# Rounding remainders of the weights made by TensorE and ScalarE, and the coupled steps written out, in a gated linear attention with two feed-forward layers

## The chip, the cores and the metric

One core of one Trainium2 chip runs the kernel; the other cores are not used. The metric is the device time of one execution in microseconds (us). The kernel before was run three times: the median is 862.19 us, the runs lie between 858.65 and 862.41 us.

## The reference, cut to what matters

```
B, H, S, D = 4, 8, 768, 48
mag = sqrt(a_re**2 + a_im**2); scale = min(mag, 0.999) / (mag + 1e-6)
for t in range(S):                          # a complex decay, per channel of the key
    S_re, S_im = ar*S_re - ai*S_im + outer(k_t, v_t), ar*S_im + ai*S_re
    y[t] = q_t @ S_re
x = y as [3072 tokens, 384]
h = x @ w_in                                # [384, 2048]
g = maximum(h, 0) + alpha * minimum(h, 0)
x2 = g @ w_out                              # [2048, 384]
# then: tokens with x2 @ w_skip > 0 go to the best of 8 experts (by x2 @ w_gate):
# out = x2 + gate * (relu(x2 @ w1[e]) @ w2[e]); the others are copied
```

All inputs are float32.

## The kernel before, in words

**Two blocks.** The first, `phase1`, does the attention and the first feed-forward layer (called the mlp here). The second, `phase2`, builds a routing table and runs the experts slot by slot (a slot is 128 tokens of one expert). Instructions of every engine, and the DMA issues of SyncE (SP), stand in an order that is written out by hand; semaphores hold them back.

**Halves and chunks.** The 3072 tokens are cut into 8 halves of 384 tokens (two halves are a batch), and each half into 3 chunks of 128. Step h does the attention of half h, the mlp of half h-1, and ahead of both the decays of half h+1 (sizes, inverse, running products: `square_gates` to `inverse`). `first_step` has no mlp: it does the attention of half 0, the decays of halves 0 and 1, and prepares the weights of the mlp. Then come steps 1 to 6 in a loop of three turns with two steps each, step 7 (without decays ahead), and the mlp of half 7 alone.

**Attention of a chunk.** VectorE (DVE) makes the decayed q and k (`decay`, L1273) once the inverse products are there (`step_inverse`, `inverse`, `scale_k`). Ten DMAs (`move_qk`, five for each part r, L350) lay them out by head in `kq`. TensorE (PE) turns k (`turn_k`, L560), makes the scores (`scores`, L551); DVE masks them (`mask_scores`, L1281); PE makes y from the values (`values`, L579) and from the state carried in (`carried_values`, L589), and k times v (`outer`, L602). ScalarE (ACT) copies y out (`high_y`, L843), DVE makes its remainder (`low_y`, L1288) and six DMAs (`move_y`, L365) lay y out as `xT`. `add_state`, `scale_state` (L855), `next_state` (L1310) and the four DMAs of `move_state` (L373) bring the state to the next chunk. There is one `kq`, and `move_qk` of a chunk waits until y of the chunk before is done.

**The mlp.** Every factor is split into a part of reduced precision (F32R, "hi") and the remainder ("lo"), and three products are made of them. The hidden width is cut into 16 tiles f. `up(n, f)` is 9 matmuls of 384 columns (L616), then ACT makes the bent part (`bend_h`, L861), DVE g (`join_g`, L1316), ACT its high part (`high_g`, L867), DVE the remainder (`low_g`, L1321), and `down(n, f)` is 9 matmuls of 394 columns (L626). `up(n, f)` waits for g of tile f-2, since the two `mlp_ps` banks alternate. `take_x2` (L880, L882) copies the result out, `store_x2` (L384, L385) writes it to memory.

**Weights.** `w_out` comes in 16 pieces and `w_in` in 6. ACT makes the high part (`high_pack`, L1004; `split_w_in`, L1009) and DVE the remainder (`low_pack`, L1502; `low_w_in`, L1508). `gate_columns` (L703) on PE multiplies the turned pieces of `w_out` with the gate's columns. The staging buffers are rings, three deep for `w_out` and two deep for `w_in` (whose ring lies in the second buffer of the decays), so a load waits until a remainder is made. PE waits for all remainders before step 1.

**Sign.** Column f of the hidden layer has `bend = 1 - alpha`, and `side` is its sign. In the kernel before, the rows of `w_out` are multiplied with `side`.

**Routing.** DVE builds, in three groups of 8 tiles, a mark of the slot (L2085), a mark of the row in the slot (L2087) and the entries (L2090); PE sums them to the table (L1889); DVE reads the table (L2110 to L2116); then the first gather goes out.

The two lines that make the remainders of the weights, and the sign in g:

```
dve.scalar_tensor_tensor(out=w_out_v[1][:, f, :], in0=whole_stage[f % DEPTH], scalar=side[:, f:f + 1],
                         in1=w_out_v[0][:, f, :].bitcast(F32), op0=ALU.mult, op1=ALU.subtract)   # low_pack
dve.tensor_tensor(w_in_v[1][...], wi_stage[n % 2], w_in_v[0][...].bitcast(F32), ALU.subtract)    # low_w_in
dve.tensor_tensor(g_parts[:, f % 4, 1, :], g[:, f % 3, :], g_parts[:, f % 4, 0, :].bitcast(F32),
                  ALU.subtract)                                                                  # low_g
```

## Time and profile before

| | |
|---|---|
| median of 3 runs (lowest, highest) | 862.19 us (858.65, 862.41) |
| time of the profiled execution | 858.82 us |
| its span, first to last instruction | 857.1 us |
| `first_step`, until the first `up` starts | 125.4 us |
| steps 1 to 6 | 433.3 us |
| step 7 | 67.4 us |
| mlp of half 7 alone | 50.8 us |
| routing | 30.7 us |
| experts | 149.5 us |

The stages follow each other, and their sum is the span. Within a stage the engines run side by side; PE is the busiest engine in the steps. Of the profiled execution's 858.82 us, 1.7 us lie outside the span.

### The profile page before, as it was taken

Reading aid. Unit: us, or ns where it says so; the run is one execution under the profiler, and the core shown is the slowest. Engines: PE = TensorE matmul, PEld = TensorE weight load, DVE = VectorE, ACT = ScalarE, POOL = GpSimd, SP = SyncE. Lnnn points to the kernel's source line nnn. Section 1 sums busy time; section 2 is a strip of 40 time slices with the busy share of each in tenths; the row PEclk is TensorE's granted clock in tenths of the full one; section 3 lists DMA queues with packets and bytes.
Section 4 is the critical chain, followed back from the end, with each engine's and each line's share of the span. In section 5 each row is a group of like instructions: output and inputs, shape, how many; then the busy total and the mean of one; then the engine's idle time right before and its main releaser. Section 6 shows DMA issues by size and latency. Waiting matters only on the chain. (4 is left out here: it accounts for less than half of the span.)

```text
span 857.1 us, 16221 instructions
## 1 busy us (share of the span) xinstructions
PE 719.2 (84%) x5454; PEld 695.8 (81%) x5454; DVE 610.4 (71%) x1252; ACT 480.6 (56%) x932; POOL 53.0 (6%) x57
## 2 busy tenths in 40 slices
PE   3334449998998999899899999999999639899996
PEld 3234349998998999889799898999999629899896
DVE  4996978997996898899699889964423373344443
ACT  7479169369649847936964993753432313233330
POOL 1000000000000000000000000000000113222222
PEclk9999679999999999999999999999999859899999
DMA  7643444344343433533533343244510276814200
GB/s 234 221 126 88 119 125 101 92 119 137 106 131 94 130 73 117 154 92 109 148 91 107 102 152 78 60 144 119 184 58 1 94 266 245 303 60 170 95 26 20
DMA packets 82443, 104.80 MB, mean 122 GB/s; under 512 B 15991, under 2 KB 68385, under 8 KB 82337
## 3 DMA queue, kind: packets, MB, share of 16 engines
q1 hardware_dynamic: 80544, 99.69, 38.9%
q0 software_dynamic: 1792, 3.76, 1.4%
q8 instruction: 59, 0.97, 0.5%
q14 instruction: 48, 0.39, 0.1%
HBM read 61.04 MB, written 12.19 MB: 85 GB/s over the span
## 5 line engine op out<-in xcount | busy, mean ns | idle before, releaser
L616 PE MATMUL mlp_ps<-xT,w_in_hi 128*128 128x384 f32 x768 | 203.1, 346 | 24.3 <-DVE g L1316 14.6
L626 PE MATMUL out_ps<-w_out_hi,g_parts 128*128 128x394 f32 x768 | 215.6, 346 | 0.0
L616 PEld LDWEIGHTS mlp_ps<-xT,w_in_hi 128*128 128x128 f32 x768 | 137.7, 190 | 32.6 <-DVE g L1316 21.4
L626 PEld LDWEIGHTS out_ps<-w_out_hi,g_parts 128*128 128x128 f32 x768 | 141.7, 188 | 0.8
L626 PE MATMUL out_ps<-w_out_lo,g_parts 128*128 128x394 f32 x384 | 131.0, 341 | 0.0
L616 PE MATMUL mlp_ps<-xT,w_in_lo 128*128 128x384 f32 x384 | 130.3, 339 | 0.0
L861 ACT ACTIVATE bent<-mlp_ps,bend_size 128x384 f32<-128x384 f32 x128 | 73.6, 575 | 90.7 <-PE mlp_ps L616 90.6
L1316 DVE SCALAR_TENSOR_TENSOR g<-mlp_ps,slope_side,bent 128x384 f32<-128x384 f32 x128 | 78.1, 611 | 57.7 <-ACT bent L861 57.4
L867 ACT ACTIVATE g_parts<-g 128x384 fp32r<-128x384 f32 x128 | 65.5, 518 | 39.4 <-DVE g L1316 35.4
L1321 DVE TENSOR_TENSOR g_parts<-g,g_parts 128x384 fp32r<-128x384 f32 x128 | 70.2, 550 | 14.5 <-ACT g_parts L867 14.4
L1982 ACT ACTIVATE hT<-mlp_ps 128x256 fp32r<-128x256 f32 x52 | 20.0, 384 | 98.6 <-PE mlp_ps L1918 98.6
L616 PEld LDWEIGHTS mlp_ps<-xT,w_in_lo 128*128 128x128 f32 x384 | 72.8, 190 | 0.0
L626 PEld LDWEIGHTS out_ps<-w_out_lo,g_parts 128*128 128x128 f32 x384 | 72.3, 188 | 0.0
L1918 PE MATMUL mlp_ps<-xT_e,w_sb 128*128 128x128 f32 x480 | 58.4, 284 | 8.0 <-issue 8.0
L1918 PEld LDWEIGHTS mlp_ps<-xT_e,w_sb 128*128 128x128 f32 x480 | 57.4, 199 | 9.5 <-issue 9.5
L2136 DVE SCALAR_TENSOR_TENSOR hT<-mlp_ps,hT 128x256 fp32r<-128x256 f32 x52 | 22.1, 424 | 60.1 <-ACT hT L1982 60.1
L855 ACT ACTIVATE s_t<-s_in,f_pair 112x96 f32<-112x96 f32 x192 | 55.0, 365 | 5.2 <-DVE s_in L1300 4.2
L1932 PE MATMUL out_ps<-w_hi,hT 128*128 128x384 f32 x208 | 56.6, 343 | 0.0
L703 PE MATMUL mlp_ps<-wgs,g 128*128 128x10 f32 x96 | 22.2, 367 | 38.0 <-DMA g<-in_w_pack 38.0
L551 PE MATMUL att_ps<-kq 112*128 112x128 f32 x384 | 52.9, 288 | 0.0
L703 PEld LDWEIGHTS mlp_ps<-wgs,g 128*128 128x128 f32 x96 | 21.4, 328 | 38.7 <-DMA g<-in_w_pack 28.1
L551 PEld LDWEIGHTS att_ps<-kq 112*128 112x128 f32 x384 | 50.5, 205 | 0.0
(157 smaller groups left out, 1208.0 us busy)
## 6 DMA issues: line engine op xcount, KB each, us to landing
kq<-qk_dec SPq DMA_DIRECT2D x96, 144.0 KB, 3.0
arena<-in_a SPq DMA_DIRECT2D x24, 384.0 KB, 4.2
arena<-in_qk SPq DMA_DIRECT2D x24, 384.0 KB, 4.7
w_sb<-in_w SPq DMA_DIRECT2D x6, 1536.0 KB, 7.5
w_raw<-in_w SPq DMA_DIRECT2D x6, 1536.0 KB, 12.2
xT<-y_parts SPq DMA_DIRECT2D x48, 144.0 KB, 2.7
arena<-in_w SPq DMA_DIRECT2D x4, 1536.0 KB, 9.2
v_nat<-in_v SPq DMA_DIRECT2D x24, 192.0 KB, 4.6
```

What stands on the lines that cost most here:

```text
L551: last = pe.matmul(ps[:, n * CH:(n + 1) * CH], kq[:, slot, 1, :], kq[:, slot, 0, :], start=True, stop=True)
L616: last = pe.matmul(ps[:, 0:HT], w_in_v[s][:, kk, f * P:(f + 1) * P], xT[n.p][:, kk, m, :], start=(kk == 0 and j == 0), stop=(kk == KT - 1 ...
L626: last = pe.matmul(out_ps[i][:, 0:DL], g_parts[:, f % 4, s, i * P:(i + 1) * P], w_out_v[m][:, f, :], start=(f == 0 and j == 0), stop=(f == ...
L703: last = pe.matmul(mlp_ps[f % 2][:, 0:GATE_COLS], turned_stage[f % DEPTH][:, kk * P:(kk + 1) * P], wgs[:, kk, :], start=(kk == 0), stop=(k ...
L855: last = act.activation(s_t[:, r, :, pair_, :], s_in[:, :, pair_, :], ACT.Copy, scale=f_pair[:, h.p, pair_, c, r:r + 1])
L861: act.activation(bent[:, f % 2, :], mlp_ps[f % 2][:, 0:HT], ACT.Relu, scale=bend_size[:, f:f + 1]).then_inc(bent_made, 1)
L867: act.activation(g_parts[:, f % 4, 0, :], g[:, f % 3, :], ACT.Copy).then_inc(g_hi, 1)
L1316: dve.scalar_tensor_tensor(out=g[:, f % 3, :], in0=mlp_ps[f % 2][:, 0:HT], scalar=slope_side[:, f:f + 1], in1=bent[:, f % 2, :], op0=ALU.m ...
L1321: dve.tensor_tensor(g_parts[:, f % 4, 1, :], g[:, f % 3, :], g_parts[:, f % 4, 0, :].bitcast(F32), ALU.subtract).then_inc(g_lo, 1)
L1918: last = pe.matmul(mlp_ps[g % 2][:, (f % 2) * P:(f % 2 + 1) * P], w1_v[p][:, kk, f * P:(f + 1) * P], xT[:, kk, :], start=(kk == 0), stop=( ...
L1932: last = pe.matmul(out_ps[0][:, 0:DM], hT[:, a, f, :], w2_v[p][b][:, f, :], start=(f == 0 and j == 0), stop=(f == NFE - 1 and j == 2))
L2136: dve.scalar_tensor_tensor(out=hT[:, 1, 2 * g:2 * g + 2, :].rearrange("p f t -> p (f t)"), in0=mlp_ps[g % 2][:, 0:2 * P], scalar=0.0, in1= ...
```

## The change

**Remainders of the weights.** ACT copies the high part with the factor -1.0 instead of `side`. PE adds the staged piece and this negated high part, both multiplied with the identity in float32, in a bank of `out_ps`; ACT copies the sum out with the factor -1.0. `w_in` is handled in 12 parts of 512 columns, `w_out` in 16 of 394. DVE's 22 instructions for it go away.

**Sign.** `side` is negated, and it is applied in the split of g: `high_g` copies with the scale `side`, and `low_g` becomes a scalar_tensor_tensor.

**Second buffer for `kq`.** The q and k of chunk 1 of half 0 go to `kq_too` (it lies in `g_parts`, which the mlp does not use yet). `qk_moved` becomes two semaphores, one for each part r, and `decay(h, c, r)` waits for its own.

**ACT issues DMAs.** In half 0, `move_qk(first, c, 1)` of all three chunks and the second half of `move_y(first, 2)` stand in ACT's queue instead of SP's.

**Orders.** `first_step` becomes `first_steps`, which covers step 1 too: packs 4 to 15 of `w_out` come during the attention of half 0 and the start of step 1, and PE no longer waits for all weights ahead of step 1 (`up` of half 0 waits for `w_in` and for the gate's columns, `down` for everything). Steps 2 to 6 are written out without the loop, in a new order on every engine. In it `bend_h(n, 0)` is ahead of `square_gates(nxt, 0)`, `low_y` and `high_y` come earlier, and SP issues `move_state(h, 2)` behind `store_x2(n)`. DVE waits for all of `state_moved` ahead of the mlp of half 7.

**Routing.** The table has three columns for a slot instead of four (token, gate high, gate low), the width is 3 x 34 instead of 4 x 33, and the row marks of the last group are made by ACT (eight Abs of 128 columns, and a Relu of 1024). The token needs no sum at the end.

The diff, cut to its core (the orders are cut to a few lines each):

```
+            def rest_of_pack(f):                                  # PE
+                pe.wait_ge(wo_hi, f + 1)
+                if f >= 1:
+                    pe.wait_ge(wo_lo, f)
+                pe.matmul(out_ps[2][:, 0:DL], ident[:, :], whole_stage[f % DEPTH], start=True, stop=False)
+                pe.matmul(out_ps[2][:, 0:DL], ident[:, :], w_out_v[0][:, f, :].bitcast(F32),
+                          start=False, stop=True).then_inc(wo_rest, 1)
+            def rest_of_w_in(m):                                  # PE
...
+                if m >= 2:
+                    pe.wait_ge(wi_lo, m - 1)
+                pe.matmul(out_ps[m % 2][:, :], ident[:, :], wi_stage[n % 2][:, at:at + 512], start=True, stop=False)
+                pe.matmul(out_ps[m % 2][:, :], ident[:, :], w_in_v[0][:, kk, to:to + 512].bitcast(F32),
+                          start=False, stop=True).then_inc(wi_rest, 1)
-                act.activation(w_out_v[0][:, f, :], whole_stage[f % DEPTH], ACT.Copy, scale=side[:, f:f + 1]).then_inc(wo_hi, 1)
+                act.activation(w_out_v[0][:, f, :], whole_stage[f % DEPTH], ACT.Copy, scale=-1.0).then_inc(wo_hi, 1)
+            def low_pack(f):                                      # ACT
+                act.wait_ge(wo_rest, f + 1)
+                act.activation(w_out_v[1][:, f, :], out_ps[2][:, 0:DL], ACT.Copy, scale=-1.0).then_inc(wo_lo, 1)
+            def low_w_in(m):                                      # ACT
...
+                act.activation(w_in_v[1][:, kk, at:at + 512], out_ps[m % 2][:, :], ACT.Copy, scale=-1.0).then_inc(wi_lo, 1)
-                act.activation(g_parts[:, f % 4, 0, :], g[:, f % 3, :], ACT.Copy).then_inc(g_hi, 1)
+                act.activation(g_parts[:, f % 4, 0, :], g[:, f % 3, :], ACT.Copy, scale=side[:, f:f + 1]).then_inc(g_hi, 1)
-                dve.tensor_tensor(g_parts[:, f % 4, 1, :], g[:, f % 3, :], g_parts[:, f % 4, 0, :].bitcast(F32),
-                                  ALU.subtract).then_inc(g_lo, 1)
+                dve.scalar_tensor_tensor(out=g_parts[:, f % 4, 1, :], in0=g[:, f % 3, :], scalar=side[:, f:f + 1],
+                                         in1=g_parts[:, f % 4, 0, :].bitcast(F32), op0=ALU.mult, op1=ALU.subtract).then_inc(g_lo, 1)
 SP, step():
...
                 if mlp_too:
                     store_x2(n)
+                move_state(h, 2)
 ACT, step():
+                if mlp_too:
+                    bend_h(n, 0)
                 if more:
                     square_gates(nxt, 0)
-                if mlp_too:
-                    bend_h(n, 0)
 ACT, first_steps(), from guess_inverse(first, 1) on:
+                high_pack(4)
+                square_gates(second, 0)
+                take_columns(6)
                 guess_inverse(first, 2)
+                move_qk(first, 0, 1)
 PE, first_steps():
+                up(first, 3)
+                rest_of_pack(14)
+                up(first, 4)
 PE, SP, ACT, DVE:
-            with pe.Fori(0, 3) as i:
-                step(Half(i, 1), True)
-                step(Half(i, 2), True)
+            for n in range(2, HALVES - 1):
+                step(Half(0, n), True)
 DVE, ahead of the mlp of half 7:
+            dve.wait_ge(state_moved, NC * HALVES * 64)
             for f in range(NF + 1):
                 pair(last_n, f)
```

## Rows read from the trace of the kernel before

**Rows 1.** The page: busy time of each engine, share of the span, instructions.

```profile
PE 719.2 (84%) x5454; PEld 695.8 (81%) x5454; DVE 610.4 (71%) x1252; ACT 480.6 (56%) x932; POOL 53.0 (6%) x57
```

**Rows 2.** Stretches; busy time of PE, PEld, DVE, ACT, POOL; granted clock; DMA.

```profile
0.00:125.40 125.40, 46.39 (x344) 44.33 (x345) 98.15 (x203) 77.01 (x127) 2.91 (x10) 0.91 0.52 148
...
125.00:130.00 5.00, 4.59 (x14) 4.60 (x15) 3.92 (x9) 4.99 (x13) 0.00 (x0) 0.50 0.90 237
...
198.60:558.70 360.10, 340.29 (x2714) 326.87 (x2713) 317.74 (x666) 256.03 (x511) 0.00 (x0) 1.00 0.39 111
558.70:626.10 67.40, 66.39 (x546) 64.45 (x545) 32.55 (x60) 28.36 (x72) 0.00 (x0) 1.00 0.48 142
```

**Rows 3.** Groups of instructions by line, first 125.4 us.

```profile
L703 PE MATMUL mlp_ps<-wgs,g 128*128 128x10 f32 x96 | 22.2, 367 | 38.0 <-DMA g<-in_w_pack 38.0
L1502 DVE SCALAR_TENSOR_TENSOR w_out_lo<-rows,side,w_out_hi 128x394 fp32r<-128x394 f32 x16 | 9.9, 623 | 2.0 <-ACT w_out_hi L1004 1.8
L1508 DVE TENSOR_TENSOR w_in_lo<-arena,w_in_hi 128x1024 fp32r<-128x1024 f32 x6 | 7.3, 1218 | 0.8 <-ACT w_in_hi L1009 0.8
```

**Rows 4.** Timeline of `first_step`, all engines (start, duration; idle before).

```profile
25.25 0.43 SPq L441 DMA_DIRECT2D arena<-in_w_in  x1
...
29.24 1.06 ACT L1009 ACTIVATE w_in_hi<-arena 128x1024 fp32r<-128x1024 f32 x1 [2.25 <-DMA arena<-in_w_in]
...
52.77 1.13 DVE L1237 TENSOR_TENSOR arena<-norms,inv 128x945 f32<-128x945 f32 x1
...
63.46 6.30 SPq L350 DMA_DIRECT2D kq<-qk_dec  x10
...
64.51 0.95 DVE L1273 TENSOR_TENSOR qk_dec<-arena 128x768 f32<-128x768 f32 x1
```

**Rows 5.** Timeline of PE, 60 to 150 us.

```profile
72.03 1.01 PE L560 MATMUL att_ps<-ident,kq 112*128 112x112 f32 x4 [13.17 <-DMA kq<-qk_dec]
...
74.77 3.65 PE L551 MATMUL att_ps<-kq 112*128 112x128 f32 x16
...
125.41 1.00 PE L616 MATMUL mlp_ps<-xT,w_in_hi 128*128 128x384 f32 x2 [6.68 <-DMA xT<-y_parts]
...
137.24 1.96 PE L551 MATMUL att_ps<-kq 112*128 112x128 f32 x16
```

**Rows 6.** Timeline of SP at the end of `first_step`.

```profile
120.14 3.89 SPq L365 DMA_DIRECT2D xT<-y_parts  x6
```

**Rows 7.** Waits of PE, 125 to 680 us: total, times, longest.

```profile
PE mlp_ps L616 <- DVE g L1316: 14.6, 21, 1.7
...
PE mlp_ps L616 <- issue: 2.9, 2, 1.5
```

**Rows 8.** Timeline of PE at the start of step 2.

```profile
202.13 0.62 PE L616 MATMUL mlp_ps<-xT,w_in_hi 128*128 128x384 f32 x2 [1.74 <-DVE g L1316]
```

**Rows 9.** Groups by line, 199 to 343 us: busy, mean ns.

```profile
L1321 DVE TENSOR_TENSOR g_parts<-g,g_parts 128x384 fp32r<-128x384 f32 x32 | 17.6, 550 | 2.3 <-ACT g_parts L867 2.3
L867 ACT ACTIVATE g_parts<-g 128x384 fp32r<-128x384 f32 x32 | 16.4, 518 | 11.1 <-DVE g L1316 11.1
L811 ACT ACTIVATE sq<-sq,shift 128x384 f32<-128x384 f32 x6 | 3.5, 611 | 0.0
```

**Rows 10.** Timeline of SP and DVE, 540 to 636 us.

```profile
554.35 2.50 SPq L373 DMA_DIRECT2D s_stack<-state  x4
...
628.38 0.62 DVE L1316 SCALAR_TENSOR_TENSOR g<-mlp_ps,slope_side,bent 128x384 f32<-128x384 f32 x1 [6.96 <-ACT bent L861]
```

**Rows 11.** DMA issues: size of each, median us to landing.

```profile
s_stack<-state SPq DMA_DIRECT2D x96, 36.0 KB, 1.9
```

**Rows 12.** Timeline of the routing.

```profile
689.15 1.22 DVE L2087 TENSOR_TENSOR w_hi<-row_of,lane 128x1024 fp32r<-128x1024 f32 x1
690.29 1.25 DVE L2090 TENSOR_TENSOR w_lo<-w_raw,factor 128x1056 fp32r<-128x1056 f32 x1
...
696.89 1.98 PE L1889 MATMUL att_ps<-w_lo,w_hi 128*128 128x132 f32 x8 [0.67 <-DVE w_lo L2090]
```

More of the change, by code:

```diff
@@ L1116, in _ @@
+                scale_state(second, 2, 1)
+                guess_inverse(third, 1)
+                guess_inverse(third, 2)
+                take_x2(first)
+            first_steps()
+            for n in range(2, HALVES - 1):
+                step(Half(0, n), True, True)
             step(Half(0, HALVES - 1), True, False)
@@ L1594, in first_step @@
                 decay(first, 0, 0)
[L1595 removed]
+                decay(first, 0, 1)
                 step_inverse(first, 1)
[L1597 removed]
                 inverse(first, 1)
```

1078 lines of the change are left out of this document (689 added, 389 removed).

## The prediction

> **What bounds the kernel now.** I read the page first: PE is busy for 84% of the span, DVE for 71%, ACT for 56% [rows 1]. A share over the span mixes stages, so next the stretches. Steps 2 to 6 take 360.1 us together, 72.0 each; step 7 takes 67.4 us with the same matmuls and half of DVE's work [rows 2]. So PE needs about 67.3 us for a step, and steps 2 to 6 spend 4.7 us each on waits. DVE is busy for 63.5 us of each: close, but second. In `first_step` it is the other way round: PE waits for DMAs, 38.0 us for pieces of `w_out` alone [rows 3] and 13.17 and 6.68 us ahead of the attention and of the first `up` [rows 5]. There the time hangs on a chain: DVE's running products end at 53.9 [rows 4], ACT and DVE make the inverse, `decay` ends at 65.5, ten DMAs follow, PE starts the attention at 72.0 [rows 5], and 53.4 us later, at 125.4, the first `up`. In these 53.4 us DVE works nearly without a gap on the decays of half 1, and `move_y` of the last chunk is issued from 120.1 to 124.0 [rows 6].
>
> **The start of the attention.** DVE loses 16 instructions of 0.623 and 6 of 1.218 us, 17.3 us together [rows 3]. Ten of the first and four of the second lie ahead of 53.9, 11.1 us, so DVE's products could end at about 42.8. What comes next is ACT's `square_products`, and ACT now has the remainders of `w_in` ahead of it, which hang on PE. The nearest row for PE's new work is the scores: 8 float32 matmuls of 128 columns are 16 records, 3.65 us at 74.8 and 1.96 us at 137.2 [rows 5]. By columns, a part of `w_in` (two matmuls of 512) costs 1.96 us at the fast rate and 3.65 at the slow one, a pack (two of 394) 1.51 or 2.81. All of it is 12 x 1.96 + 16 x 1.51 = 47.7 us, or 88.8. PE has the room (it is busy for 46.4 of the 125 us [rows 2]), but the ring of two buffers makes rounds: 4.0 us from the issue of a piece to ACT's split, 1.05 us for the split [rows 4], two parts on PE, an ACT copy of about 0.6 (518 ns for 384 columns [rows 9], by columns 0.69 for 512 as a bound), 9.6 us in all. ACT's own square, root, log and exp of the gates come first, so the first split ends at about 16 and the first two pieces are through at about 27; two more rounds give 46. That is later than 42.8, so ACT, not DVE, releases the inverse (it was busy for 77 of the 125 us [rows 2], so it has room in total, but not early). From the products to the end of `decay` it was 11.6 us (53.9 to 65.5); it stays 11.6, as two more copies of ACT come in and two of DVE's pieces go: about 57.6. Then come the DMAs. On one queue ten issues took 6.30 us, and PE started 2.3 us behind the last [rows 4, 5]. With five on ACT's queue it is 3.2 us, but ACT has a square to do and the gates of half 1 are being loaded; I take 63.3 instead of 72.0, a gain of 8.7 us. Bounds: at the slow rate the rounds become 13 us, `square_products` falls to about 56, and nothing is gained (0); with no wait on the weights at all the 11.1 and 3.2 us are gained (14).
>
> The issue split is where the Trainium skill speaks against the change. Its page "DMA: Bandwidth & Descriptors", section "Issuing engines are not separate DMA queues", says that DMAs of different issuers run on the same 16 engines and that a second issuer only saves the time of issuing, usually small relative to the DMA. Here the row has 0.63 us for an issue and 2.3 us from the last issue to PE, so ten issues are longer than a landing and the saving should be real; by the page it would be near nothing, and the sum 3 to 5 us higher.
>
> **From there to the first `up`.** `kq_too` and the split queue let chunk 1 come some 7 us earlier, but DVE's queue of the decays of half 1 is as long as before, less one pack (0.6) and one wait of about 1 us. The masks of chunk 2 stand behind it. So most of that is hidden behind DVE. `move_y` of chunk 2 goes on two queues, 3.89 us of issues become 1.9 [rows 6], but `up(first, 0)` also waits for `take_columns(15)`, which in ACT's queue is behind `scale_state(first, 2, 0)`; that gives back about 1.2. PE's work in between (ten packs, eight gate columns, the attention) is about 40 us at the fast rate and 65 at the slow; it would have to be fast for most of it, and I take it so, since the queue is dense. 53.4 becomes about 52.6, and the first `up` comes at 115.9, 9.5 us earlier. Bounds: 45 (DVE freed and all waits gone) and 65.
>
> **Step 1** has packs 14 and 15 on PE, 3.0 us, and no other release; the slow start (the first `up` runs for 5 us at a granted clock of 0.50, the lower of the two levels, 1.2 GHz [rows 2]) may be shorter, as PE works just before. Cost: 1.4 us, from 0 to 4.
>
> **Steps 2 to 6.** The loop's edge shows as "issue" on PE, 2.9 us in two places. Written out, it goes. PE waits 14.6 us for g in 21 places [rows 7], and the largest of these is at the start of a step, 1.74 us [rows 8]: ACT does `take_x2` and a square ahead of `bend_h(n, 0)`. The new order puts `bend_h` first. I laid DVE's and PE's new queues side by side with the durations of before: in the middle of a step DVE is 3 to 7 us ahead of PE, at the end it is 1 to 2 us behind, so `join_g(n, 0)` comes about 4.2 us into the next step and PE waits 1.1 us, then 0.6, with about 0.5 elsewhere: 67.3 + 2.2 = 69.5 us. The sign adds to it: `low_g` becomes the kind of `low_pack`, a scalar_tensor_tensor with a scalar column, 623 ns for 394 elements [rows 3] against 550 ns for 384 now [rows 9], so some 0.06 us each, 1.0 us a step on DVE, of which I put half on PE's path, as DVE ends the step behind it: 70.0 us. The five steps gain 360.1 - 350 = 10.1, the loop's edges in it. Bounds: 2.9 (only the edges) to 20 (68.0 a step, hardly a wait left). The scale column costs ACT 0.09 us for each of 128 `high_g` (518 ns without such an operand, 611 with one [rows 9]), 1.5 us in a step; ACT is busy for 51 us a step [rows 2] and hides it, apart from 0.1 us in g's chain at a step's start. If ACT's slack were gone it would be 1.5 us a step.
>
> **The mlp of half 7.** Here a wait is added. `move_state` of the last chunk stands behind `store_x2` of half 6, which waits for `take_x2`. Now that store is issued by about the time the first `join_g` of half 7 starts, 628.4 [rows 10]. In the new order four issues of 2.50 us together follow [rows 10] and 1.9 us to land [rows 11]: DVE passes at about 632.7, some 4.2 us later. Behind it in DVE's queue is every `join_g`, and `up(n, 2)` of PE waits for the first. PE has two `up` (3.1 us) to do meanwhile, as before, when it did not wait. So 4.2 us are lost, and PE, having stood still, may run slow for a while: 6.68 us of idling were followed by 5 us at the slow rate, worth 2.5. I take 5.0 us, from 3.5 to 7.
>
> **Routing.** DVE's chain has three groups of 0.35 + 1.14 + 1.17 us (by their starts). One row mark of 1.14 goes to ACT, which is idle there and has 4 us to do about 3.5 us of work. The entries shrink from 1056 to 816 elements, 0.25 us each. PE's last eight matmuls shrink from 132 to 102 columns, 1.98 to 1.53 us [rows 12]. One step of the reading goes, 0.1. Gain 1.14 + 0.75 + 0.45 + 0.1 = 2.4 us, from 1 to 3.
>
> **Sum.** 9.5 - 1.4 + 10.1 - 5.0 + 2.4 = 15.6 us off the profiled execution's 858.82 gives 843.2. Two of the three runs of before lie 3.4 us above that execution (862.19 and 862.41 against 858.65), so for a median I add half of it, 1.7: 844.9, in round numbers 845 us. Memory traffic of instructions written out rather than looped over is not in the sum: no row prices it.
>
> **Rivals.**
> **A.** The steps gain only their loop edges, because a new wait takes the place of the old: DVE is then busy for 64.5 of 70 us, so any slip of its queue shows on PE. Then 7.2 us less are gained: 852. For it: DVE's load, and its lag at the end of a step. Against: three of the four waits at the start have one clear cause, which goes. Chance 0.22.
> **B.** The weights hold back the first stage: PE at the slow rate for half of it, or no gain from the second queue. The first `up` comes at about 123 and the gain is 2.5 instead of 9.5: 852. For it: the scores at 74.8 went at the slow rate [rows 5], and gaps lie before each group in that stage. Chance 0.2.
> **C.** More is gained: DVE's 17.3 us come through in full in the first stage (first `up` at 108) and the steps reach 68.5. 845 - 8 - 7.5 = 829.5. Chance 0.12.
> **D.** Slower. The same mechanism as B, at full strength: PE stays at the slow rate throughout `first_step`, and its queue becomes the bound: 12 us until it may start, 43.8 + 39.3 for 12 parts and 14 packs, 22.2 for the gate columns [rows 3], 24 for the attention (46.4 less 22.2), 141 instead of 125.4. With the rest of the sum (6.1 gained) the time is 858.8 + 15.6 - 6.1 + 1.7 = 870. It decides from a first `up` at 131.5 on. Against it: a PE that is never idle left the lower level after 5 us, at 130 [rows 2]. Chance 0.06.
> **E.** The change hardly does what it says in time (both A and B, and the 5 us lost): 859 to 864 us, chance 0.05.
> My forecast has the rest, 0.35; its own range is 838 to 850.
>
> **How the numbers follow.** The range that leaves 2 in 10 out runs from 832 (the nearer part of C) to 858 (A and B, and most of both together). About 0.5% (4.3 us) is what a measurement of this kernel can tell from no change. Faster than 857.9 are the forecast, A, B, C and a little of the others, 0.88; within 0.5% 0.06; slower than 866.5 0.06.
>
> **What would show it.** The first attention matmul at about 63 and the first `up` at about 116; steps of 70 us with PE waiting about 1 us on g at their start and no "issue"; a wait of DVE on the state's DMAs ahead of the mlp of half 7, with 4 to 5 us of PE idle; a gather 2.4 us sooner after the routing starts. I am wrong if PE's identity matmuls run at 3.6 us a part, if the first `up` is after 122, or if the steps stay above 71.

## The result and the profile after

The changed kernel takes 855.19 us (median of 20 runs, 850.09 to 863.23); the kernel before, on the same chips, 859.49 us (20 runs, 857.03 to 862.41). The medians differ by 4.3 us. The ratio, estimated from all runs, is 0.9958 with a 95% interval of 0.9942 to 0.9974: 0.42% or 3.6 us less. I had forecast 845, within 832 to 858. The direction was right and the time lies within the range, but the gain is 4 us and not 15.6.

The execution whose profile is shown took 863.23 us, the longest of the 20 and the one among them that counts as slow (over 1.5% above the fastest), so its lengths are set beside those of other profiles with the same code (below).

The page of the changed kernel, busy time of each engine (beside [rows 1]):

```profile
PE 761.6 (88%) x5566; PEld 712.4 (83%) x5566; DVE 601.6 (70%) x1228; ACT 497.0 (58%) x961; POOL 54.7 (6%) x56
```

DVE lost 8.8 us in all, not the 17.3 of the remainders: 128 `low_g` at 611 ns instead of 550 took 7.8 of them back. PE has 42 us more of busy time.

The stretches, changed kernel (the columns of [rows 2]): to the attention, to the first `up`, step 1, steps 2 to 6, step 7, the mlp of half 7, and from there to the first gather; then three pieces of special interest.

```profile
0.00:67.10 67.10, 38.25 (x113) 21.52 (x113) 40.71 (x90) 43.14 (x68) 4.65 (x11) 0.92 0.55 163
67.10:124.00 56.90, 46.39 (x337) 35.10 (x337) 42.84 (x91) 33.54 (x80) 0.00 (x0) 0.79 0.53 148
124.00:197.70 73.70, 72.75 (x561) 68.82 (x562) 65.37 (x134) 53.25 (x104) 0.00 (x0) 0.98 0.39 100
197.70:553.30 355.60, 338.15 (x2714) 326.53 (x2713) 321.46 (x666) 263.18 (x507) 0.00 (x0) 1.00 0.40 112
553.30:622.20 68.90, 67.39 (x553) 65.86 (x553) 34.69 (x63) 31.99 (x78) 0.00 (x0) 1.00 0.46 136
622.20:681.40 59.20, 54.12 (x290) 53.48 (x288) 18.39 (x32) 19.06 (x38) 0.00 (x0) 0.94 0.07 23
681.40:703.30 21.90, 7.22 (x28) 6.41 (x28) 14.96 (x43) 10.65 (x18) 2.90 (x16) 0.57 0.91 331
...
630.60:635.00 4.40, 4.40 (x14) 4.40 (x15) 1.59 (x3) 1.68 (x3) 0.00 (x0) 0.50 0.00 0
...
102.00:118.00 16.00, 14.33 (x63) 10.62 (x63) 8.99 (x11) 7.27 (x13) 0.00 (x0) 0.51 0.54 152
```

The attention starts at 67.1 and not at 63.3; the first `up` at 124.0 and not at 115.9; steps 2 to 6 take 355.6 and not 350; the mlp of half 7 takes 59.2, 8 us more than the 51.1 that the kernel before takes from the same mark (its first `up` to its last `down`). The last row is a part of why this execution was long: for the 16 us from 102 on PE ran at half clock, and its first `up` came 5 us later than in most other profiles with the same first stage.

The mlp of half 7, timeline of the changed kernel (start, duration; idle before):

```profile
624.37 0.49 SPq L396 DMA_DIRECT2D x_rows<-rows  x1
...
624.91 3.72 SPq L384 DMA_DIRECT2D s_stack<-state  x4
...
629.93 1.14 DVE L1577 SCALAR_TENSOR_TENSOR g<-mlp_ps,slope_side,bent 128x384 f32<-128x384 f32 x2 [9.18 <-DMA s_stack<-state]
...
630.60 1.01 PE L649 MATMUL mlp_ps<-xT,w_in_hi 128*128 128x384 f32 x2 [5.07 <-DVE g L1577]
...
631.72 0.84 PE L649 MATMUL mlp_ps<-xT,w_in_hi 128*128 128x384 f32 x2
```

`move_state` stands behind the store, as foretold. Its four issues took 3.72 us where I had put 2.50 [rows 10], `join_g` was released by their landing, PE idled for 5.07 us, and then a pair of matmuls took 0.84 us that had taken 0.51 before the wait: the granted clock was 0.50.

Start of the attention and first `up`, timeline of PE (beside [rows 5]), and what ACT and DVE did between:

```profile
48.55 1.58 ACT L975 ACTIVATE sq<-arena 128x768 f32<-128x768 f32 x2
...
49.43 0.56 DVE L1499 TENSOR_TENSOR norms<-sq 128x384 f32<-128x384 f32 x1 [4.69 <-ACT sq L975]
...
58.31 1.83 DVE L1531 TENSOR_TENSOR qk_dec<-arena 128x768 f32<-128x768 f32 x2
...
67.07 0.98 PE L590 MATMUL att_ps<-ident,kq 112*128 112x112 f32 x4 [9.01 <-DMA kq<-qk_dec]
...
123.96 0.58 PE L649 MATMUL mlp_ps<-xT,w_in_hi 128*128 128x384 f32 x2 [2.40 <-ACT rows L1147]
```

Waits of PE in steps 2 to 6, kernel before ([rows 7] has them from 125 to 680 us):

```profile
PE mlp_ps L616 <- DVE g L1316: 12.9, 18, 1.7
...
PE att_ps L579 <- DVE probs L1281: 2.7, 5, 0.7
```

And in the changed kernel:

```profile
PE att_ps L609 <- DVE probs L1539: 7.0, 6, 1.6
PE mlp_ps L649 <- DVE g L1577: 6.7, 7, 1.3
PE att_ps L590 <- issue: 2.3, 2, 1.2
```

The wait on g was halved, but the values of chunk 1 now wait 7.0 us in five steps for the masked scores, where they had waited 2.7, and 2.3 us of "issue" (PE waits for nothing that the profile shows) are left with no loop.

### The profile page after: what moved, and what is told of

The parts are those of the page before. It is cut to its first block and busy times, and to the rows that moved or that the text cites. A ratio compares the mean times of both kernels' runs of the same rounds, so it can differ in the third digit from the quotient of the medians.

```text
span 861.1 us, 15608 instructions
## 1 busy us (share of the span) xinstructions
PE 761.6 (88%) x5566; PEld 712.4 (83%) x5566; DVE 601.6 (70%) x1228; ACT 497.0 (58%) x961; POOL 54.7 (6%) x56
## 3 DMA queue, kind: packets, MB, share of 16 engines
q0 software_dynamic: 1792, 3.76, 1.4%
## 5 line engine op out<-in xcount | busy, mean ns | idle before, releaser
L649 PEld LDWEIGHTS mlp_ps<-xT,w_in_hi 128*128 128x128 f32 x768 | 138.5, 191 | 23.5 <-DVE g L1577 19.7
L1023 ACT ACTIVATE g_parts<-g,side 128x384 fp32r<-128x384 f32 x128 | 77.4, 610 | 74.5 <-DVE g L1577 56.5
L1582 DVE SCALAR_TENSOR_TENSOR g_parts<-g,side,g_parts 128x384 fp32r<-128x384 f32 x128 | 76.9, 611 | 3.9 <-ACT g_parts L1023 3.9
L580 PE MATMUL att_ps<-kq 112*128 112x128 f32 x368 | 51.1, 289 | 0.0
L1539 DVE TENSOR_TENSOR probs<-att_ps,mask 128x512 f32<-128x512 f32 x48 | 32.6, 685 | 23.6 <-PE att_ps L580 23.6
L1531 DVE TENSOR_TENSOR qk_dec<-arena 128x768 f32<-128x768 f32 x48 | 45.0, 953 | 1.7 <-DMA kq<-qk_dec 0.4
```

Source lines behind the costliest of these rows:

```text
L580: last = pe.matmul(ps[:, n * CH:(n + 1) * CH], kq_of(h, c)[:, slot, 1, :], kq_of(h, c)[:, slot, 0, :], start=True, stop=True)
L649: last = pe.matmul(ps[:, 0:HT], w_in_v[s][:, kk, f * P:(f + 1) * P], xT[n.p][:, kk, m, :], start=(kk == 0 and j == 0), stop=(kk == KT - 1 ...
L1023: act.activation(g_parts[:, f % 4, 0, :], g[:, f % 3, :], ACT.Copy, scale=side[:, f:f + 1]).then_inc(g_hi, 1)
L1531: dve.tensor_tensor(qk_dec[:, r, :, :, :], qk_raw[m][:, :, :, :], G, ALU.mult).then_inc(qk_made, 1)
L1539: dve.tensor_tensor(probs[:, half * PAIRS:(half + 1) * PAIRS, :], ps[:, :].rearrange("p (h t) -> p h t", h=PAIRS), mask[:, :].unsqueeze(1) ...
L1582: dve.scalar_tensor_tensor(out=g_parts[:, f % 4, 1, :], in0=g[:, f % 3, :], scalar=side[:, f:f + 1], in1=g_parts[:, f % 4, 0, :].bitcast(F ...
```

## The experiments

Sixteen kernels ran, each 5 to 12 times, beside the kernel before. Most start from the changed kernel with the state first (the first experiment), whose runs lie closer together. A number in square brackets behind a ratio is its 95% interval, 1 to 3 us to either side. Where I give the first `up` or the length of a step, it is read from the first `up` matmuls of the one profiled execution.

### The wait ahead of the mlp of half 7

**State first.** In step 7 of the changed kernel:

```
-                store_x2(n)
-                move_state(h, 2)
+                move_state(h, 2)
+                store_x2(n)
```

> The changed kernel with one pair exchanged in step 7: SyncE moves the state of the last chunk (four DMAs) ahead of the two stores of x2 of half 6, as the kernel before did; all else as changed. Theory: the late state costs about 8 us in the changed kernel: TensorE stood still for 5.07 us and then ran at half its clock for some 6 us more. With the order put back the mlp of half 7 takes about 51 us instead of 59.0 and the time falls from 855.2 to 847 to 849 us, ratio to the kernel before 0.986 to 0.988. Rival 1, the price of the forecast: only the idle time comes back and the slow clock comes anyway, 850 to 851. Rival 2: the store was needed early (for the take of x2), so a new wait takes the place of the old one and the time stays at 855.

846.78 us (843.84 to 848.96), ratio 0.9838 [0.9818, 0.9857]: 8.4 us faster than the changed kernel, just beyond what was expected. The first row is the mlp of half 7; the second is 16 us of its first stage, which is the same code as in the changed kernel:

```profile
617.20:668.40 51.20, 51.16 (x289) 50.70 (x287) 18.38 (x32) 18.96 (x39) 0.00 (x0) 1.00 0.07 26
...
102.00:118.00 16.00, 11.16 (x110) 8.24 (x108) 11.97 (x18) 11.26 (x22) 0.00 (x0) 0.98 0.63 175
```

**Late state in the kernel before.** The opposite edit, with the wait of DVE on `state_moved`:

> The kernel before with only the added wait: in step 7 the state of the last chunk is moved behind the stores of x2 of half 6, and VectorE waits for all state moves ahead of the mlp of half 7. The mirror of the run with the state first. Theory: idle time of TensorE of about 5 us and some 3 us of slow clock behind it, so the kernel before loses 7 to 8 us: 859.5 becomes 867, ratio 1.008 to 1.010, and the mlp of half 7 takes 58 to 59 us instead of 50.8. The forecast's own price was 5.0 us (864.5, ratio 1.006). Rival: in the old order the store comes at another moment, the wait is shorter, and less than 2 us are lost.

867.14 us, ratio 1.0086 [1.0068, 1.0104]: 7.4 us slower. The mlp took 58.3 us. The same wait and the same half clock in the other kernel:

```profile
634.81 1.01 PE L618 MATMUL mlp_ps<-xT,w_in_hi 128*128 128x384 f32 x2 [5.06 <-DVE g L1318]
...
635.94 0.84 PE L618 MATMUL mlp_ps<-xT,w_in_hi 128*128 128x384 f32 x2
```

**The wait filled.** In the changed kernel (state late), ahead of the third `up` of half 7 (the wait for the free bank is left out here):

```
+                if f == 2:
+                    for _ in range(19):
+                        pe.matmul(att_ps[..][:, 0:P], ident[:, :], ident[:, :], ...)
```

> The changed kernel as it is (state late), with 19 products of the identity with itself between the second and the third up of half 7, where TensorE stands still for 5.07 us. Base: 855.2 us, mlp of half 7 of 59.0 us against 50.8 before. Theory: 5.07 of the 8.2 us are the wait and 3.1 the half clock that follows it; with TensorE busy the clock stays at 1.00 and the mlp takes 55.9 us: 852.1 us, ratio 0.991. Rival: the clock falls all the same, or the filling pushes the next up later: 855 or more, ratio 0.996.

The timeline of that execution (a float32 matmul shows as two records, so 19 are x38):

```profile
620.22 4.40 PE L896 MATMUL att_ps<-ident 128*128 128x128 f32 x38
...
625.44 0.61 PE L649 MATMUL mlp_ps<-xT,w_in_hi 128*128 128x384 f32 x2 [0.82 <-DVE g L1581]
...
626.06 0.51 PE L649 MATMUL mlp_ps<-xT,w_in_hi 128*128 128x384 f32 x2
```

The next `up` began as late as before, but at full speed, and the mlp took 56.4 us instead of 59.2. So of 8 us some 5.2 are the wait and 2.8 the clock behind it. The time, 849.12 us, ratio 0.9885 [0.9859, 0.9911], fell by 6.1 us, which is more than the 2.8 that the trace accounts for; where the rest came from is open (its profiled execution also had the shortest experts part of all, 151.8 us from the first gather to the end).

### Steps 2 to 6

**Loops written out** in the kernel before, nothing else:

```
-            with pe.Fori(0, 3) as i:
-                step(Half(i, 1), True)
-                step(Half(i, 2), True)
+            for n in range(1, HALVES - 1):
+                step(Half(0, n), True)
```

> The kernel before with its loop over three pairs of steps written out on SyncE, TensorE, ScalarE and VectorE, each queue's order as before. Theory of the forecast: only the loop's edges go, 2.9 us of issue on TensorE: 856.6 us, ratio 0.9966. Rival: instructions that are written out have to be fetched as they are run, which shows as new short issue gaps on TensorE (the changed kernel has gaps of about 1 us of this kind in its steps); then 1 us or more of the 2.9 comes back, and the time is 858 to 860.

857.38 us, ratio 0.9971 [0.9956, 0.9986]. Steps 2 to 6 took 355.9 us, 4.3 less than the 360.2 of the kernel before between its first `up`s, with no "issue" wait among PE's. The steps alone gained more than the 2.9 us of edges, and the time less, 2.4; the two differ by no more than single profiled executions do.

**The sign alone** in the kernel before:

```
-  act.activation(g_parts[.., 0, :], g[..], ACT.Copy)
-  dve.tensor_tensor(g_parts[.., 1, :], g[..], g_parts[.., 0, :], ALU.subtract)
+  act.activation(g_parts[.., 0, :], g[..], ACT.Copy, scale=side[:, f:f + 1])
+  dve.scalar_tensor_tensor(out=g_parts[.., 1, :], in0=g[..], scalar=side[:, f:f + 1], in1=g_parts[.., 0, :], ..)
```

> The kernel before with only the sign moved: w_out is split without the sign (a plain copy and a tensor_tensor), high_g carries the column as scale and low_g is a scalar_tensor_tensor with that column. Theory of the forecast: low_g costs 0.06 us more, 1.0 us a step on VectorE, half of it on TensorE's path: seven steps give 3.5 us, less about 1 us from sixteen cheaper instructions in the first stage: 862 us, ratio 1.003. Rival 1: VectorE has room for it, nothing changes (ratio 0.999 to 1.001). Rival 2: it is on the path in full, with ScalarE's 0.09 us for each high_g on g's chain too, 2 us a step or more: 870 and over.

865.21 us, ratio 1.0057 [1.0043, 1.0071]: 5.4 us slower, between the theory (862) and rival 2 (870). Two waits had grown. At the loop's edges "issue" was 4.6 us instead of 2.9. At the start of steps 2, 4 and 6 PE waited 2.2 us for g instead of 1.74 [rows 8], and behind these waits the clock fell to half for a moment; in the kernel before it stayed at 1.00 there. 5 us of step 2:

```profile
205.00:210.00 5.00, 5.00 (x24) 4.96 (x23) 3.71 (x8) 4.60 (x9) 0.00 (x0) 0.72 0.84 268
```

**No sign**, state first: `high_g` and `low_g` as before, and no sign anywhere.

> The changed kernel with the state first, and without bend's sign on g: high_g is a plain copy and low_g a tensor_tensor, as in the kernel before; the sign is left out altogether, so channels whose bend is negative come out with the wrong sign. Base: the run with the state first, 846.8 us, ratio 0.984. Theory, from the run with the sign alone (5.4 us slower): the sign costs 0.7 to 0.8 us a step here too, so the time falls by 5 us to 842, ratio 0.978. The forecast's price was 0.5 us a step, 3.5 us: 843.3, ratio 0.980. Rival: in the kernel before most of the 5.4 us were the clock, which fell after the longer stops at the loop's edges; without a loop the sign is hidden, less than 1.5 us is gained, ratio 0.982 or more.

899.32 us, ratio 1.0454 [1.0426, 1.0482]. This time says nothing about the sign: other values of x2 send other tokens to other experts, and from the end of the mlp to the end of the program it took 235 us instead of 179. Up to there the trace can be read. Steps 2 to 6 without the sign:

```profile
193.70:543.60 349.90, 336.92 (x2714) 326.53 (x2713) 316.79 (x666) 255.93 (x508) 0.00 (x0) 1.00 0.41 114
```

And with it, in the version with the state first:

```profile
193.60:548.30 354.70, 338.65 (x2715) 326.84 (x2714) 321.49 (x666) 263.18 (x507) 0.00 (x0) 1.00 0.40 113
```

The sign costs 4.8 us in five steps, 0.96 each, as much as it adds to DVE (321.49 - 316.79 = 4.7); I had put half of that on PE's path. ACT has 7.25 us more too (263.18 - 255.93), which I had called hidden; the two were not tried one without the other.

**The old order** in steps 2 to 7 on all four queues, state first, all else as changed (no diff: the bodies of the four `step` functions are those of the kernel before):

> The changed kernel with the state first, and in steps 2 to 7 the order of instructions of the kernel before on all four queues; still written out, with the sign on g, and with the changed first two steps and routing. Base: 846.8 us, steps 2 to 6 of 70.9 us, 70.2 without the sign. The kernel before written out has 71.2. Theory: the order was worth what the sign took: without it the steps are at 72.1 (71.2 and the sign's 0.9), and the time is 846.8 + 5 x 1.2 + 0.5 = 853.3 us, ratio 0.992; TensorE's waits on g at a step's start are 2.9 us again instead of 1.4. The forecast had 1.9 us a step for the order (71.4 without the loop's edges to 69.5): 856.5. Rival: the order gains nothing, 847 us.

851.39 us, ratio 0.9921 [0.9889, 0.9952], 4.6 us slower than with the new order. Steps 2 to 6 took 360.1 us against 354.7. PE's waits in them with the old order:

```profile
PE mlp_ps L648 <- DVE g L1581: 12.9, 12, 2.2
PE att_ps L608 <- DVE probs L1543: 3.5, 5, 0.9
PE att_ps L608 <- ACT k_back L979: 2.0, 5, 0.4
```

And with the new one, state first:

```profile
PE att_ps L612 <- DVE probs L1542: 7.0, 6, 1.5
PE mlp_ps L652 <- DVE g L1580: 6.4, 6, 1.3
PE att_ps L593 <- issue: 1.4, 2, 0.8
```

The new order takes 6.5 us out of the wait on g and 2.0 out of that on k, and puts 3.5 into that on the masked scores.

### The first stage

**Remainders on VectorE**, state first, the changed order of all else:

```
-                rest_of_w_in(..)  rest_of_pack(..)      (TensorE)
-                low_w_in(..)      low_pack(..)          (ScalarE)
+                dve.scalar_tensor_tensor(out=w_out_lo, in0=stage, scalar=-1.0, in1=w_out_hi, ..)
```

> The changed kernel with the state first, and the remainders of the weights made by VectorE again (6 scalar_tensor_tensor of 1024 and 16 of 394 columns, 6 and 4 of them ahead of the running products' end), none by TensorE and ScalarE; all else in the changed order. Base: 846.8 us; the attention started at 66.9 and the first up at 118.6 there. Theory of the forecast: VectorE's 11 us ahead of the products' end come back, the attention starts at about 72 to 75, the first up at 124 to 126, and step 1 is some 3 us shorter without two packs on TensorE: 850 us, ratio 0.988. Rival 1: the attention is held by ScalarE's queue and the DMAs, so it starts at 67 to 69 and the time is 844 to 847, ratio 0.981 to 0.985: the moved remainders gained nothing. Rival 2: the first up comes 5 us later, with nothing back in step 1: 852.

867.10 us, ratio 1.0074 [1.0048, 1.0099], 20 us slower than with the remainders on PE. The attention started at 70.2 (3.3 us later), the first `up` at 136.8 (18 later). The stretch between:

```profile
70.20:136.80 66.60, 35.85 (x296) 34.58 (x297) 47.78 (x101) 30.74 (x72) 0.00 (x0) 0.66 0.46 127
```

PE waited for masked scores in it, 12.06 us ahead of 103.4 and 6.98 ahead of 126.8. The places of the packs in DVE's queue were mine, and the kernel before, with places chosen for them, has its first `up` at 125.4; so 20 us is what this order loses without the move, not what the move is worth by itself. No run has the move alone in the kernel before, and none leaves out the second buffer for `kq`: what each gives is not shown.

**Moves on SyncE**, state first: the three `move_qk` and the half `move_y` that ACT issues go back to SP's queue, each behind its other half.

> The changed kernel with the state first, and the moves that ScalarE issues in the first stage (three of qk, half of the last y) back on SyncE's queue. Base: 846.8 us. Theory of the forecast: ten issues in a row take 3.1 us more than five beside five, so the attention starts 3 us later, and the last y 1.9 us later: the first up comes 3 to 5 us later and the time is 850 to 852, ratio 0.988 to 0.990. Rival, by the rule of the Trainium skill that the forecast cited (a second issuer saves only the time of issuing): the time stays within 1 us, 846 to 848, since ScalarE's compute was held up by its own issues. Rival 2: ScalarE's issues cost more than they save: 844 or less.

855.23 us, ratio 0.9921 [0.9892, 0.9950], 8.4 us slower, more than any of the three expected. But the attention started earlier, at 64.9. The timeline of the ten moves ahead of it, on SP's queue alone:

```profile
57.18 6.30 SPq L361 DMA_DIRECT2D kq<-qk_dec  x10
```

And on both, state first:

```profile
58.56 3.31 SPq L361 DMA_DIRECT2D kq<-qk_dec  x5
...
59.42 3.37 ACTq L958 DMA_DIRECT2D kq<-qk_dec  x5
```

Their landings by size (the last figure is the median from issue to landing in us), on one queue:

```profile
kq<-qk_dec SPq DMA_DIRECT2D x4, 144.0 KB, 3.4
kq<-qk_dec SPq DMA_DIRECT2D x2, 64.0 KB, 3.1
kq<-qk_dec SPq DMA_DIRECT2D x4, 16.0 KB, 2.7
```

And on two:

```profile
kq<-qk_dec SPq DMA_DIRECT2D x2, 144.0 KB, 4.2
kq<-qk_dec ACTq DMA_DIRECT2D x2, 144.0 KB, 4.9
...
kq<-qk_dec SPq DMA_DIRECT2D x2, 16.0 KB, 4.9
kq<-qk_dec ACTq DMA_DIRECT2D x2, 16.0 KB, 4.4
```

Issued in half the time, each transfer took 1 to 2 us longer, and the last came no sooner: from the first issue to PE it was 7.7 us on one queue (57.18 to 64.88) and 8.3 on two (58.56 to 66.88). The Trainium skill says in "DMA: Bandwidth & Descriptors", section "Issuing engines are not separate DMA queues", that a second issuer saves no more than the time of issuing, as all share the same DMA engines; at this place the trace agrees with it and not with my 3.1 us. Later it is otherwise. SP's queue had no gap of over 0.1 us from 90 to 114 us in this run:

```profile
93.55 6.25 SPq L361 DMA_DIRECT2D kq<-qk_dec  x10
99.84 0.58 SPq L439 DMA_DIRECT2D rows<-in_w_pack  x1
100.47 0.43 SPq L349 DMA_DIRECT2D arena<-in_qk  x1
...
105.39 4.27 SPq L376 DMA_DIRECT2D xT<-y_parts  x6
```

There the moves of chunk 2 and of the y stand in line behind packs and loads, each issue costs 0.4 to 0.7 us, the last `move_y` was issued at 121.66 instead of 113.81, and the first `up` came at 127.5 instead of 118.6. Not all of these 9 us are the queue: PE's clock in the stage was 0.74 instead of 0.93, and the scores of chunk 2 took 3.76 us instead of 2.03. The first stage scatters by several us with the same code, so how the 8.4 us divide is open. So far as these two traces go, the second queue paid where the first was full of issues, not where the DMA engines were (while the ten moves went on two queues, the DMA share was 0.9 in most slices).

**The small loads first**, state first: `load_small` ahead of the third gates, as in the kernel before.

> The changed kernel with the state first, and the three small loads (slope, gate and skip weights) issued where the kernel before had them, ahead of the third gate load and of the first piece of w_in. Base: 846.8 us; TensorE began at 12.4 us there and at 10.6 before. Theory: the small loads are issued in less time than the 6.46 us that one of them took behind w_in, TensorE starts 2 us sooner and the rounds of w_in's parts with it, which release ScalarE's square of the products: the attention starts 1 to 2 us sooner and the time is 845 to 846. Rival: the loads pushed back (the third gates, w_in) are later now and hold VectorE's products instead: nothing is gained or 1 us lost.

851.52 us, ratio 0.9903 [0.9871, 0.9935]: slower by about 4.7 us. The attention started at 65.5 and the first `up` at 122.6. PE did begin 2.2 us sooner, at 10.1, but the first split of w_in, pushed back, held its remainder until 17.2 instead of 16.1. So the gain at the attention's start that the theory named is within the scatter, and the loss is more than the rival's 1 us. Its cause is open: the later first `up` may be the clock of this one execution (0.79 in the stage ahead of it, 0.93 with the state first), but the median rose as well.

**Last two packs on VectorE**, state first: the remainders of packs 14 and 15 by two scalar_tensor_tensor behind `low_g(first, 1)`.

> The changed kernel with the state first, and the remainders of the last two packs (14 and 15) made by VectorE in step 1, right behind low_g of the second tile, not by TensorE and ScalarE. Base: 846.8 us, step 1 of 75.0 us. Theory: step 1 lost 3.3 us against the kernel before, and the two packs on TensorE are most of it: step 1 takes 72.5 us, the time is 844.3, ratio 0.981. Rival: step 1 is longer for its new order and for what stands ahead of its g's, so it stays at 74.5 or more: 846 to 847.

848.53 us, ratio 0.9856 [0.9826, 0.9885]; no difference to 846.8 is shown. Step 1 took 74.2 us instead of 75.0: PE had less work, but waited 2.5 us on DVE's g and masks, where no such wait is listed with the packs on PE.

**Waits filled in the first stage**, state first: 28, 4, 4 and 10 products of the identity with itself.

> The changed kernel with the state first, and TensorE kept busy in four waits of the first stage by products of the identity with itself (128 columns, into a bank that nobody reads then): 28 ahead of the attention, 4 ahead of the remainder of pack 11, 4 ahead of the values of chunk 2, 10 ahead of the first up. Base: 846.8 us, first up at 118.6 (117.1 to 124.0 in the runs of the same first stage), step 1 of 75.0. Theory: the first stage gained less than forecast because TensorE's clock is at 0.50 from 57 to 74 us and again for 7 to 17 us around 102 to 125. With the engine kept busy it stays at 1.00: the first up comes at 114 to 116, step 1 takes 72.5, the time is 841 us, ratio 0.978. Rival 1: VectorE's queue of decays sets the end of the stage, so TensorE's clock matters little: 845 to 847. Rival 2: the products stand in the way, 849 or more.

845.38 us, ratio 0.9839 [0.9811, 0.9867]: the ratio of the version it starts from, so no gain is shown. Yet in the profiled execution both lengths came as the theory had them: first `up` at 115.3, step 1 of 72.3 us at full clock:

```profile
115.30:187.60 72.30, 71.18 (x560) 67.22 (x561) 65.51 (x134) 52.99 (x104) 0.00 (x0) 1.00 0.39 99
```

So the filled waits went with 2.7 us less in step 1 (72.3 instead of 75.0), in this execution. That the clock alone is worth this much is not shown: in the last experiment it was 1.00 in step 1 too, and the step took 73.6. Nor is it shown to be the cause of the missing gain in the median.

### Routing, and the sign at no cost

**Routing only**, in the kernel before.

> The kernel before with only the changed routing and experts part (the smaller table, one row mark on ScalarE). Base: 859.5 us. Theory of the forecast: 2.4 us less, 857.1, ratio 0.9972. The comparison of the two traces shows 1.7 us less from the start of the routing to its end: 857.8, ratio 0.998. Rival: the last eight matmuls of the table take as long with 102 columns as with 132 (both traces show 1.95 to 1.98 us), and the row mark on ScalarE is late, so that less than 0.8 us is gained.

858.58 us, ratio 0.9986 [0.9970, 1.0003], 1.2 us and not told from zero by the time alone. The trace is sharper: from the last `down` to the first gather 22.0 us against 23.5 in four profiles with the old routing. In the changed kernel:

```profile
694.58 1.00 DVE L2439 TENSOR_TENSOR w_lo<-w_raw,factor 128x816 fp32r<-128x816 f32 x1
...
698.04 3.65 PE L2232 MATMUL att_ps<-w_lo,w_hi 128*128 128x102 f32 x16 [0.46 <-DVE w_lo L2439]
```

DVE's last group ends at 699.4, but PE's last sixteen matmuls follow one another without a gap until 701.7: 0.23 us each, where those of 132 columns took 0.25 [rows 12]. The weight loads beside them took 0.22 us each in both kernels (8 in 1.78 us), and the granted clock was 0.50 there in both. PE took over as the bound, and the shorter tables saved it 0.02 us a matmul where I had counted 0.06.

**Sign by GpSimd in place**, state first: both parts of each pack multiplied by the column of signs, 32 times `pool.tensor_scalar(w_out_v[s][:, f, :], .., side[:, f:f + 1], None, ALU.mult)`.

> The changed kernel with the state first, and the sign off g and back in w_out: once the two parts of a pack are there, GpSimd multiplies both by the sign's column in place (32 tensor_scalar of 394 columns, from some 65 us on), and the first down waits for it. high_g is a plain copy and low_g a tensor_tensor. Base: 846.8 us. Theory: the sign on g costs 0.9 us in each of steps 2 to 6 and 0.4 in steps 1 and 7 (from the trace without the sign), so 846.8 - 5.5 = 841.3 us, ratio 0.978. Rival 1: GpSimd and VectorE slow one another down, VectorE is the queue behind which the first stage's masks stand, and the first up comes 3 us or more later: 844 and over. Rival 2: the last packs are signed too late for the first down: a wait of some us in step 1.

847.96 us, ratio 0.9870 [0.9842, 0.9898]. The steps gained as expected (2 to 6: 350.5 us), and the start lost it, as both rivals had it: the first `up` at 122.3, step 1 of 76.3 us.

**Signed identity**, state first: the signs are in the matrix that PE multiplies by anyway.

```
-  pe.matmul(out_ps[2][:, 0:DL], ident[:, :], whole_stage[..], ..)
+  pool.tensor_scalar(signed[:, f % 3, :], ident[:, :], side[:, f:f + 1], None, ALU.mult)
+  pe.matmul(out_ps[2][:, 0:DL], signed[:, f % 3, :], whole_stage[..], ..)
+  (ScalarE) high_pack: scale=w_side[:, f:f + 1], where w_side = -side
```

> The changed kernel with the state first, and the sign in w_out at no cost in the steps: high_pack scales by a column of signs, and the pack's remainder is made with an identity whose diagonal carries the signs of that pack (16 made by GpSimd, 128 x 128 each, from the start on). high_g is a plain copy, low_g a tensor_tensor; the output is that of the reference. Base: 846.8 us. Theory: the 0.9 us of each of steps 2 to 6 and 0.4 of steps 1 and 7 come back and nothing is lost in the first stage, since GpSimd works for some 0.4 us a pack where the version with 32 products in place took 1.6 each: 841.5 us, ratio 0.979. Rival: the signs are needed ahead of the first pack, and the first rounds of w_in and packs come later; the first up comes 2 us or more later and 843 to 848 us result.

843.67 us (841.16 to 845.71), ratio 0.9813 [0.9786, 0.9841]: the lowest median of all, 11.5 us less than the changed kernel and 16 less than the kernel before. GpSimd took 1.09 us for each signed identity and not 0.4, but the first `up` came at 116.8, no later than without them. Steps 2 to 6:

```profile
190.90:542.00 351.10, 338.55 (x2714) 328.31 (x2713) 316.96 (x666) 256.20 (x508) 0.00 (x0) 1.00 0.42 114
```

The median gained 3.1 of the 5.3 us expected over the version with the state first; the two intervals overlap.

**Both**, signed identity and filled waits:

> The changed kernel with the state first, the signed identity and the filling of TensorE's waits in the first stage, all together. Theory: both gains add up, 5 and 6 us off 846.8: 836 us, ratio 0.973. Rival: the first stage's gain from the clock doesn't come or is used up by the packs' new wait for the signs: 841 to 843, ratio 0.98.

844.35 us, ratio 0.9816 [0.9790, 0.9843]: the gains did not add up, and the rival (841 to 843) is the nearer. In its profile the first `up` came at 124.2, with PE at a clock of 0.79 in the 58 us before it. Filling the waits does not make the first stage safe.

## Why the prediction was wrong

Three steps failed most. In steps 2 to 6 the forecast put the waits on the masked scores at nothing and half of the sign's cost on PE's path: 5.5 us gained and not 10.1. In the first stage it took 3.1 us for the second queue that the landings took back, and PE at the fast rate for most of it: 6.0 and not 9.5. In the mlp of half 7 the added wait and the half clock behind it cost 8.1 and not 5.0.

Term by term; "measured" is the mean over the profiles that share the code in question, since single ones differ by some us.

| term | forecast | measured | from |
| --- | --- | --- | --- |
| first `up` earlier | 9.5 | 6.0 | 125.4 (five profiles, 124.6 to 126.0) to 119.4 (five, 117.1 to 124.0) |
| step 1 | -1.4 | -3.0 | 71.7 to 74.7 |
| steps 2 to 6 | 10.1 | 5.5 | 360.6 (three) to 355.1 (three) |
| mlp of half 7 | -5.0 | -8.1 | 51.1 to 59.2; by time 8.4 and 7.4 |
| routing | 2.4 | 1.6 | 23.5 to 21.9 |

The sum of the measured terms is 2.0 us; the times say 4.3, and 2.2 to 5.0 by the ratio's interval. The experts part, which I left out, varied from 151.8 to 160.4 us between the profiles, so the rest may lie there; nothing here shows it.

Apart from the saving by the second queue, the mechanisms named were found, and every term of the table came out on the same side, worse than forecast. The forecast's own range, 838 to 850, would have held only if such errors cancelled.

**The attention's start.** It came at 66.3 in the mean (63.7 to 67.7) and not at 63.3. The chain was as described: ACT's square released the inverse, at 48.6 in the changed kernel's profile and not at 46, and the 11.6 us behind it held (60.1). The rounds were late where PE was slow: the first two parts of `w_in` took 3.6 us each and all later ones 1.9, so the prediction's own sign of being wrong (3.6 us a part) held for two parts of twelve. Among the twelve profiles with the remainders on PE, the square began at 44.0 to 46.5 in the six in which the second part was already fast, at or before the 46 of the forecast, and at 46.4 to 49.0 in the six with two slow parts. The other failed step is "With five on ACT's queue it is 3.2 us": the landings took back what the issues gave, and from the last decay to PE it was 6.9 us, as before with 6.6. Here the trace is on the side of what the Trainium skill says in the section that the prediction cites, and the forecast should have given its 3 us away.

**From there to the first `up`.** I called it hidden behind DVE and forecast 52.6; it was 53.1 in the mean, but from 51.5 to 56.9 for the same code. The longest goes with PE's half clock from 102 to 118 us (0.51 against 0.98, above). This was in rival B. The second queue was worth more here than I had priced: with the moves on one queue the time rose by 8.4 us, with SP's queue full and PE's clock lower.

**Step 1.** Two packs at 3.0 us were priced against a slow start that "may be shorter". The step took 3.0 us more, the whole of the packs: with the state first PE still began it with 5.4 us at 0.50. It was 72.3 us with the waits ahead of it filled.

**Steps 2 to 6.** The loop's edges gave 4.3 us (forecast 2.9). The sign took 4.8 (forecast 2.5). The order gave 5.4 with the sign (360.1 to 354.7) where the forecast had 9.6: 12.5 us from 72.0 to 69.5 a step, less the edges. That step failed most: I counted only waits on g, and let the values of chunk 1, whose masks moved behind two `low_g`, wait for nothing. They wait 7.0 us, 3.5 more than in the old order, a part of rival A. Without the sign the steps took 70.0, half a microsecond above my 69.5. The 67.3 us that I took for PE's own work came from a step 7 whose mark, 558.7, lies 1.5 us behind its first `up`; from first `up` to first `up` PE is busy for 67.7 of its 68.7 us, and for 67.7 a step in steps 2 to 6 with the state first (338.65 in five). So a step of 70.9 is 67.7 of work and 3.2 of waits, where I had 67.3, 2.2 and 0.5 for the sign.

**The mlp of half 7.** Wait 5.1 instead of 4.2, since the four issues took 3.72 us and not 2.50; slow clock 2.8 instead of 0.8. I had the row for the clock (5 us at 0.50 behind an idle time of 6.68 [rows 2, 5]), worked out 2.5 from it, and then took a third of it.

**Routing.** PE's columns shrank by 23% and its time a matmul by 8%.

Of the rivals, A and B (852 each) both came in part. By the time (855.19) they are about as near as E (859 to 864, both of them and the 5 us lost); by what happened E is the nearest, and it was given 0.05. A and B were treated as alternatives, though nothing makes them exclude one another.

## What to carry to other kernels

A wait that is added ahead of a dense stretch of matmuls can cost its length and then the half clock behind it, here half as much again; look for it first, since exchanging two lines of a DMA queue was worth 8.4 us, twice what the whole change gained. A second queue for DMAs gave nothing here while the transfers filled the DMA engines, and helped where the first queue was full of issues. And with VectorE busy for 64 of 71 us, a dearer form of an instruction cost the step as much as it cost VectorE; put the factor where another instruction is made anyway, such as the identity of a matmul. Last, price the terms that gain and the terms that lose with the same care: take a cost that a row shows (here the 2.5 us of half clock) whole.

## What the hardware showed that I had not expected

- The granted clock fell after a wait of TensorE of about 5 us, stayed at 0.50 (1.2 GHz) for some 5 us of work, and did not fall when the same wait was filled with products of the identity.
- The length of a wait did not say alone whether the clock would fall: with the sign alone in the kernel before it was 0.70 to 0.72 in the 6 us behind waits for g of 2.2 us (at 203, 350 and 497 us), and 1.00 behind the loop's edges with 2.45 and 2.11 us (at 273 and 420).
- The first one or two parts of `w_in` took 3.6 us on TensorE and the later ones 1.9, while the profile gives the granted clock as 1.00 from 12 to 28 us.
- With the same code the stretch ahead of the first `up` ran at a clock of 0.51 in one execution and 0.98 in another; the changed kernel's runs spread over 13 us, the kernel before's over 5.
- Matmuls of 102 columns took nearly as long as those of 132: eight in 1.95 us and in 1.98, and in a row of sixteen 0.23 us each, all at a granted clock of 0.50.
- Four issues of `move_state` took 2.50 us in a step and 3.72 directly behind the two stores.
